# Retention and top-1 experts on one core: a ring of nine row chunks that shares memory with the gather buffers, and the last three chunks routed as one group

## The edit

The ring has nine chunks. Its slots 6 to 8 are the same memory as three of the four gather buffers (gather k uses row (k + 3) % 4 of them, so that gather 0 has the one row that no chunk uses). Chunks 9, 10 and 11 are one group, whose routing begins after the loop; the order around `up(0)` is adapted on TensorE, ScalarE and VectorE. On TensorE the scores of chunk 1 come after the values of chunk 0 instead of before them.

```diff
-GROUPS = ((0, 1, 2), (3, 4, 5), (6, 7, 8), (9, 10), (11,))
+GROUPS = ((0, 1, 2), (3, 4, 5), (6, 7, 8), (9, 10, 11))
-RING = 6
+RING = 9
+def xg_slot(k):
+    return (k + XG - 1) % XG
...
-        xr = sb("x_rows_sb", [P, RING, XW])
+        rows_sb = sb("x_rows_and_gathered", [P, RING + 1, XW])
+        xr, xg = rows_sb[:, 0:RING, :], rows_sb[:, RING + 1 - XG:, :]
-        xg = sb("x_gathered", [P, XG, XW])
...
# gpsimd
-            nc.gpsimd.memset(xr[:, :, DM:XW], 0.0).then_inc(xr_zero, 1)
+            nc.gpsimd.memset(xr[:, 0:RING + 1 - XG, DM:XW], 0.0).then_inc(xr_zero, 1)
...
-                    out=xg[:, k % XG, :]...
+                    out=xg[:, xg_slot(k), :]...
...
-            scatter_x(g - 2, GROUPS[g - 2])
-            scatter_x(g - 1, GROUPS[g - 1])
-            scatter_x(g, GROUPS[g])
+            for g in range(FIRST_PART + 1, len(GROUPS)):
+                scatter_x(g, GROUPS[g])
# scalar
             def rows_out(m):
                 if m >= RING:
                     act.wait_ge(x_out[m % RING], 16 * (m // RING))
+                if m == RING + 1 - XG:
+                    act.wait_ge(xg_zero, 1)
...
+            logits_out(NX - 1)
             x_high(0, 0)
-            keep_row(g)
-            logits_out(NX - 1)
-            exps(g)
             rows_out(NX - 1)
             w_high(0, 1, 0)
-            keep_row(g + 1)
-            exps(g + 1)
+            keep_row(g)
+            exps(g)
# vector
+            route_a(g)
             tile_meta(0, 0)
             x_low(0, 0)
             route_b(g)
-            route_a(g + 1)
             route_c(g)
-            route_b(g + 1)
+            h_sum(0, 0)
             route_d(g)
-            route_c(g + 1)
-            h_sum(0, 0)
-            route_d(g + 1)
             static_idx()
# tensor
             for m in range(NX):
-                if m + 1 < NX:
+                if 0 < m < NX - 1:
                     qk(m + 1)
...
                 values(m)
+                if m == 0:
+                    qk(1)
+            rows_and_logits(NX - 1)
             x_transpose(0, 0)
-            codes(g)
-            rows_and_logits(NX - 1)
-            cols(g)
...
-            up(0, {(0, 2): rank_before_last, (1, 1): last_codes, (2, 3): last_cols, (3, 2): last_rank})
+            up(0, {(0, 2): last_codes, (1, 3): last_cols, (2, 3): last_rank})
```

More of the change, by code:

```diff
@@ L407, in gather @@
                 pool.indirect_dma_start(
-                    out=xg[:, k % XG, :].bitcast(i32), out_offset=None, in_=x_sorted[:, :],
+                    out=xg[:, xg_slot(k), :].bitcast(i32), out_offset=None, in_=x_sorted[:, :],
                     in_offset=bass.IndirectOffsetOnAxis(ap=col, axis=0),
@@ L444, in _ @@
             gather_unit(0)
-            g = len(GROUPS) - 1
-            scatter_x(g - 2, GROUPS[g - 2])
-            scatter_x(g - 1, GROUPS[g - 1])
-            scatter_x(g, GROUPS[g])
+            for g in range(FIRST_PART + 1, len(GROUPS)):
+                scatter_x(g, GROUPS[g])
             pool.wait_ge(dm, DMETA["static_idx"])
@@ L573, in _ @@
                     w_high(0, 0, SPLIT_AT.index(m + 1))
-            g = len(GROUPS) - 2
+            g = len(GROUPS) - 1
+            logits_out(NX - 1)
             x_high(0, 0)
-            keep_row(g)
-            logits_out(NX - 1)
-            exps(g)
             rows_out(NX - 1)
             w_high(0, 1, 0)
-            keep_row(g + 1)
-            exps(g + 1)
+            keep_row(g)
+            exps(g)
             w_high(0, 1, 1)
@@ L859, in tile_meta @@
                 dve.wait_ge(xg_in[k % XG], 16 * (k // XG + 1))
-                V.tensor_copy(prob[:, k:k + 1], xg[:, k % XG, DM:DM + 1])
+                V.tensor_copy(prob[:, k:k + 1], xg[:, xg_slot(k), DM:DM + 1])
                 V.scalar_tensor_tensor(out=sidx[:, k:k + 1], in0=inv, scalar=4096.0,
-                                       in1=xg[:, k % XG, DM + 1:DM + 2], op0=ALU.mult,
+                                       in1=xg[:, xg_slot(k), DM + 1:DM + 2], op0=ALU.mult,
                                        op1=ALU.add).then_inc(meta_done, 1)
@@ L1170, in x_transpose @@
                 for i in range(KD):
-                    last = nc.tensor.transpose(x_ps(u, t)[:, i, :], xg[:, k % XG, i * P:(i + 1) * P], ident)
+                    last = nc.tensor.transpose(x_ps(u, t)[:, i, :], xg[:, xg_slot(k), i * P:(i + 1) * P], ident)
                 last.then_inc(xt_done, 1)
@@ L1251, in _, with last_codes, last_cols, last_rank @@
                 values(m)
-            g = len(GROUPS) - 2
+                if m == 0:
+                    qk(1)
+            g = len(GROUPS) - 1
+            rows_and_logits(NX - 1)
             x_transpose(0, 0)
-            codes(g)
-            rows_and_logits(NX - 1)
-            cols(g)
-            def rank_before_last():
-                rank(g)
[L1261 to L1268, removed]
+            def last_codes():
+                codes(g)
+            def last_cols():
+                cols(g)
+            def last_rank():
+                rank(g)
                 totals()
-            up(0, {(0, 2): rank_before_last, (1, 1): last_codes, (2, 3): last_cols, (3, 2): last_rank})
+            up(0, {(0, 2): last_codes, (1, 3): last_cols, (2, 3): last_rank})
             down(0, 0)
```

## The program it belongs to

```python
# q, k, v: (2, 8, 768, 64)
for t in range(S):
    state = gamma * state + einsum('bhd,bhe->bhde', k[:, :, t], v[:, :, t])
    y[:, :, t] = scale * einsum('bhd,bhde->bhe', q[:, :, t], state)
x = y.transpose(0, 2, 1, 3).reshape(B, S, 512)
logits = x @ w_gate                          # 8 experts
local_gate = sigmoid(x @ w_local)
for b in range(B):
    for s in range(S):
        fresh = argmax(logits[b, s])
        e = fresh if s == 0 or local_gate[b, s] < 0.5 else prev_e
        prev_e = e
        p = softmax(logits[b, s])
        out[b, s] = p[e] * (relu(x[b, s] @ w1[e]) @ w2[e])     # 512 -> 1024 -> 512
```

## The kernel as it stood

| | before |
|---|---|
| time, median of 3 runs | 270.12 us (268.6 to 270.27) |
| profiled execution, its own time | 270.17 us |
| profiled execution, span | 267.9 us |
| TensorE matmul (PE) busy | 249.7 us, 93% |
| TensorE weight load (PEld) busy | 214.2 us, 80% |
| VectorE (DVE) busy | 165.8 us, 62% |
| ScalarE (ACT) busy | 107.6 us, 40% |
| GpSimd (POOL) busy | 79.4 us, 30% |
| mean granted TensorE clock | 0.976 |

### Profiler output for the unedited kernel

The page is one execution under the profiler, slowest core; times in us unless marked ns, Lnnn a source line. Parts: engine busy times, 40 slices in busy tenths (PEclk is TensorE's granted clock), DMA queues, the critical chain, the costliest instruction groups (busy, mean ns, idle before and its releaser), DMA issues.

```text
span 267.9 us, 5367 instructions
## 1 busy us (share of the span) xinstructions
PE 249.7 (93%) x2109; PEld 214.2 (80%) x2109; DVE 165.8 (62%) x361; ACT 107.6 (40%) x176; POOL 79.4 (30%) x70
## 2 busy tenths in 40 slices
PE   8799996898899889999999999999999999999990
PEld 3588885687696777997898898799789879989970
DVE  0444972659779779874674866657477485746211
ACT  2123631215561058445353553725345264463101
POOL 3564469064445310500222205024021302102111
PEclk9999999579999999999999999999999999999998
DMA  7999979922232999965559286575836729200010
GB/s 217 407 407 382 361 278 291 414 89 104 86 121 79 330 392 365 307 186 237 163 209 336 65 339 204 208 233 165 355 98 257 285 113 288 90 2 39 10 42 7
DMA packets 16666, 57.34 MB, mean 214 GB/s; under 512 B 2511, under 2 KB 2767, under 8 KB 16640
## 3 DMA queue, kind: packets, MB, share of 16 engines
q1 hardware_dynamic: 13248, 47.24, 48.8%
q0 software_dynamic: 3392, 9.74, 9.8%
HBM read 51.56 MB, written 6.82 MB: 218 GB/s over the span
## 4 chain that ended last, share of the span: by engine, by line
PE 76%; DVE 9%; DMA 6%; issue 3%; POOL 2%; SPq 1%; ACT 1%; POOLq 0%; ACTq 0%
PE ps L1221 28%; PE ps L1192 28%; PE ps L1188 3%; PE ps L1060 3%; DMA qkv_sb<-qkv 3%; DMA x_sorted<-x_rows_sb,slot 3%; PE ps L1097 2%; PE ps L1171 2%; PE ps L1049 2%; PE ps L1072 2%; PE ps L1082 2%; PE ps L1217 1%; DVE expert_row L697 1%; DVE h_summed L876 1%; DVE w_lo L651 1%
## 5 line engine op out<-in xcount | busy, mean ns | idle before, releaser
L651 DVE TENSOR_TENSOR w_lo<-w_raw,w_hi 128x1024 fp32r<-128x1024 f32 x64 | 77.4, 1218 | 8.6 <-ACT w_hi L525 8.6
L1192 PE MATMUL ps<-xT_split,w_hi 128*128 128x208 f32 (+3 forms) x448 | 75.4, 274 | 0.0
L1221 PE MATMUL ps<-w_hi,hT_split 128*128 128x512 f32 (+3 forms) x224 | 73.5, 397 | 0.6 <-DVE w_lo L651 0.6
L1192 PEld LDWEIGHTS ps<-xT_split,w_hi 128*128 128x128 f32 x448 | 68.4, 191 | 1.1 <-DVE xT_split L868 0.4
L525 ACT CAST w_hi<-w_raw 128x1024 fp32r<-128x1024 f32 x64 | 65.5, 1048 | 0.0
L425 POOL DMA_INDIRECT out<-y_rows,scatter_idx x16 | 20.7, 1297 | 137.9 <-DVE y_rows L909 130.7
L1192 PE MATMUL ps<-xT_split,w_lo 128*128 128x208 f32 (+3 forms) x224 | 61.4, 274 | 0.0
L1221 PEld LDWEIGHTS ps<-w_hi,hT_split 128*128 128x128 f32 (+3 forms) x224 | 39.8, 178 | 12.9 <-issue 1.6
L1221 PE MATMUL ps<-w_lo,hT_split 128*128 128x512 f32 (+3 forms) x112 | 44.1, 394 | 0.0
L1192 PEld LDWEIGHTS ps<-xT_split,w_lo 128*128 128x128 f32 x224 | 42.9, 191 | 0.0
L547 ACT ACTIVATE hT_split<-ps 128x416 fp32r<-128x416 f32 (+3 forms) x28 | 13.8, 494 | 36.5 <-PE ps L1192 36.5
(11 more groups left out here) (150 smaller groups left out, 281.5 us busy)
## 6 DMA issues: line engine op xcount, KB each, us to landing
w_raw<-w SPq DMA_DIRECT2D x64, 512.0 KB, 6.1
qkv_sb<-qkv SPq DMA_DIRECT2D x24, 512.0 KB, 7.4
c_attn_sb<-c_attn SPq DMA_DIRECT2D x1, 512.0 KB, 5.6
c_attn_sb<-c_attn SPq DMA_DIRECT2D x1, 292.0 KB, 6.7
out<-y_rows,scatter_idx POOLq DMA_INDIRECT x16, 3.3
x_sorted<-x_rows_sb,slot POOLq DMA_INDIRECT x12, 3.0
x_gathered<-x_sorted,gather_idx_sorted POOLq DMA_INDIRECT x12, 6.2
c_route_sb<-c_route SPq DMA_DIRECT2D x1, 185.0 KB, 9.1
```

The costliest lines, as they stand in the source:

```text
L651: V.tensor_tensor(w_lo[s % 2][:, half, at], raw[s % 2][:, half, at], w_hi[s % 2][:, half, at].bitcast(fp32), ALU.subtract).then_inc(w_rdy, 1)
L1192: last = MM(h_ps(u, i)[:, b, 0:n], w[par][:, 0, cols_], xs[:, u % 2, k, x, 0:n], start=(k == 0 and w is w_hi and x == 0), stop=(k == KD - ...
L1221: last = MM(d_banks[t][0:n, :], hT[:, k, x, at], w[par][:, 1, cols_], start=(k == 0 and w is w_hi and x == 0), stop=(k == KF - 1 and x == 1))
```

## Forecast, written ahead of the run

The prediction took TensorE to pace the chunk loop, and TensorE or VectorE to limit what follows. It summed 270.1 - 7.3 (ring wait and low clock) - 0.5 (routing) = 262.3 us, and predicted 262.0 us, range 259.3 to 265.0.

## On the chip

The edit cost 0.79% of the run time.

The changed kernel takes 272.05 us (median of 26 runs, 268.49 to 276.83) where the kernel before takes 269.14 us (median of 26, 267.07 to 271.38). The ratio is 1.0079, 95% interval 1.0052 to 1.0106: 0.8% slower, where about 3% faster was predicted. Ratios here leave out the executions that were more than 1.5% above the fastest of their kernel (for the changed kernel 8 of the 26, at a mean granted clock of 0.955 to 0.972), so they are not the quotients of the medians given.

A forecast was written before the change was run, and what follows sets the result against it.

The forecast's parts named there:

- The ring wait and the low clock behind it: In the chunk loop: TensorE's 3.65 us idle and 4.4 us from half clock go, 8.0 us together, 7.3 us kept.
- all on the path, because from the loop's end on TensorE or VectorE is the limit and no load sets the pace: From the loop's end on: the 8.0 us saved in the loop shortens the whole kernel; 0.9 of it taken as kept.
- The strongest way to lose: After the loop: slow scatter of chunks 3 to 5, tile 0 4.7 us late, all 8 us given back, 270 us.
- the 1 us at most that was allowed for it: After the loop: tile 0's gather, behind scatters issued while weight loads fill the DMA engines, may arrive up to 1 us late.
- One routing pass less: After the loop: first up projection about 0.7 us later, VectorE at h about 1.3 us sooner, net gain 0.5 us.
- come no sooner: After the loop: the last three scatters go together, so tile 1's gather and expert 1's weights gain no time.
- The moved first scores: At the kernel's start: the moved scores wait for their load anyway, so the move changes nothing.

## Afterwards

### Why the prediction was wrong

The main cause of the outcome, shown: the ring took away the wait for the scatter, and in its place VectorE waited for GpSimd. In the changed kernel the subtraction that makes one piece's low half (of expert 0's first weights) took 3.92 us instead of 1.19, TensorE idled 2.53 us behind it and ran 6.5 us at a granted clock of 0.52. With this piece split one chunk earlier, and nothing else changed, the loop ended at 62.0 us instead of 67.4, the kernel took 266.79 us instead of 272.05, and the ratio to the kernel before went from 1.0079 to 0.9907. With three of GpSimd's four products cut to one head or head pair instead, the subtraction took 1.19 us at its old place. That gets the kernel below the time of before, but not to the 262.0 us forecast: the rest is the stretch after the loop, 3.5 us longer where 0.5 us shorter was forecast, and about 0.9 us at the start.

The ends of the loop in the profiled executions give the account (us):

| | loop ends | from there to the end | span |
|---|---|---|---|
| before | 68.8 | 199.1 | 267.9 |
| before, early split | 67.5 | 200.1 | 267.6 |
| ring of nine alone | 65.3 | 200.8 | 266.1 |
| ring of nine, early split | 61.3 | 200.8 | 262.1 |
| merged group alone | 64.3 | 202.3 | 266.6 |
| the change, early split | 62.0 | 202.4 | 264.4 |
| the change | 67.4 | 202.6 | 270.0 |

From before to the change: -7.5 (ring and early split against before), +0.7 (first scores moved, and the merged group, which these runs do not tell apart: 62.0 against 61.3), +5.4 (the wait for GpSimd: 67.4 against 62.0), +3.5 (after the loop: 202.6 against 199.1), which is the +2.1 us of the spans. These are single executions, and how long the clock stays low differs between them (with the merged group alone the loop ended at 64.3 us though the ring wait was there, since the clock did not fall); the timed ratios carry the verdicts.

Point by point:

- The ring wait and the low clock behind it were put at 8.0 us, and 7.3 us of them as kept. In two single traces the size is about right: with the ring of nine and the early split the loop ended 7.5 us earlier. The medians give less, 265.68 against 269.84 us, 4.2 us. 1.7 us of the difference came back after the loop (200.8 against 199.1 us), where TensorE waited 1.60 us for the gather of tile 0; the rest lies in all likelihood in which executions were profiled, as that of before had more low clock than most (0.976 granted, where the median of those timed beside this run was 0.984) and that with the ring and the early split had less (0.995, the others 0.978 to 0.989). The ring of nine alone brought only 0.4% (268.12 us, ratio 0.9958).
- The step that failed is "all on the path, because from the loop's end on TensorE or VectorE is the limit and no load sets the pace". It looked for what loads and scatters would do once the wait was gone, and kept VectorE's instructions at the durations that they had while GpSimd stood idle. Without the wait, VectorE reached the subtraction at 44.9 us, inside GpSimd's four products (43.3 to 47.8 us), which it had come after until then. This took back 5.4 us of the loop.
- The strongest way to lose was said to be that tile 0's gather comes late after the loop and TensorE idles into the low clock once more. The form was right, and the place and cause were wrong: it was VectorE's wait inside the loop. Tile 0's gather was late by 1.6 us when the loop ended at 61.3 us, more than the 1 us at most that was allowed for it; in the changed kernel it cost nothing, as its transposes came later.
- One routing pass less was to bring h about 1.3 us sooner and a net 0.5 us: wrong in sign. The first up projection began 4.35 us after the loop instead of 2.9 (0.7 us later was forecast, it was 1.5), because `rows_and_logits`, ScalarE's copy and the whole first routing step of three chunks now stand before `x_low`, VectorE's part of tile 0; h came 10.5 us after the loop instead of 10.05. Before, the scatters of chunks 9 and 10 went out from 7.6 us after the loop on, and only that of chunk 11 came behind them; now all three wait for the routing of all three chunks, 10.1 us after the loop (77.50 us). The gather of tile 1, which was to "come no sooner", was issued 16.4 us after the loop instead of 13.9, took 2.78 us to issue instead of 1.31, and TensorE waited 1.28 us for it. The second up projection began 23.4 us after the loop instead of 21.4 and ran at 0.59 granted for its first 4.2 us. With the merged group alone the kernel took 271.41 us, ratio 1.0065 (1.0006 to 1.0124). How much of this is the order and how much the lone group of three was not tried apart.
- The moved first scores were put at nothing, since they "wait for their load anyway": 0.9 us lost. The scores of chunk 2 had waited for their load (13.10 us); behind the moved scores of chunk 1 they wait for VectorE's masking of chunk 1 (14.00 us). This is read in the traces and was not timed alone.

The Trainium skill, page "SBUF — State Buffer", section "Who interferes with whom", says that a VectorE instruction with both inputs in SBUF contends with a GpSimd instruction that reads SBUF, and that the one issued first keeps the other out for its whole length. By that rule, the trace agrees in that there is a wait: 3.92 us with two SBUF inputs beside GpSimd, and, with the early split, 1.22 us beside GpSimd for `scores_masked`, whose one input is in PSUM. Asked of the new order, it would have shown the collision but not its length: one product of GpSimd was under way when the subtraction was issued, and ended 0.6 us later, yet the subtraction was held up for 2.7 us.

### What to carry to other kernels

When a change takes away a wait, lay the instructions behind it over what the other engines do at their new times; durations read from rows hold only for the neighbours that they had. On VectorE and GpSimd, keep long instructions with two SBUF operands out of each other's runs, and look first for one whose time has tripled when an expected gain is missing. A change made of several parts is better timed in parts: here the ring was a gain (0.9958), the merged group a loss (1.0065), and moving one piece by one chunk was worth more in the changed kernel (1.0079 to 0.9907) than either, and nothing in the kernel before (0.9991).

### What the runs showed of the hardware that was not expected

- The wait for GpSimd lasted over three of its instructions, not one: the low half was issued at 44.92 us and ended at 48.84 us, as if it had begun only when the run ended at 47.75 us, though one product ended at 45.5 us and the next at 46.8 us. It looks as if GpSimd's next instruction came first each time; with the ring alone it was the same (3.93 us, ended 1.1 us after the run).
- Small instructions are caught as well. With the early split, one of 128x1 elements and SBUF inputs alone took 1.26 us beside a product of GpSimd:

```profile
49.45 1.26 POOL L397 TENSOR_TENSOR q_decayed<-qkv_sb,c_attn_sb 128x512 f32<-128x512 f32 x1 [0.95 <-PE ps L1098]
...
49.46 1.26 DVE L766 SCALAR_TENSOR_TENSOR count_first_where_not<-count_first 128x1 f32<-128x1 f32 x1
```

- GpSimd's indirect DMAs were longer to issue beside a low half of weights: 2.77 to 2.78 us for the gather of tile 1 in all four kernels with the merged group, against 1.00 to 1.01 us for the two gathers behind it. Each ended about 0.9 us after the low half beside it: at 86.61 us in the changed kernel, where the low half ended at 85.69 us. So did the 1.31 us gather of the kernel before (84.00 and 83.08 us) and a 2.73 us gather of tile 0 with the ring alone (64.07 and 63.12 us). In the changed kernel this made the issue 1.5 us longer than before, which is more than the 1.28 us that TensorE waited for this gather. The Trainium skill, page "SBUF — State Buffer", section "Who interferes with whom", reports that a `tensor_tensor` was not seen to stall a DMA, and infers that it leaves the writing of descriptors alone; these traces point the other way for indirect DMAs. No run took the low half away from there, so the cause is argued from the overlap and the ends alone, and not shown.
- An idle of TensorE is not always followed by the low clock: after 2.80 us idle at 47 us the merged group alone kept a granted clock of 1.00, while after 2.53 us at 50 us the changed kernel had 0.52 for 6.5 us.
